# The first four attention tiles' outputs are turned on chip by TensorE, without a way through DRAM

**Profiler page.** How to read it: one execution, slowest core, us unless ns; L and a number is a source line. 1 busy time by engine, 2 the same in 40 slices (tenths; PEclk the granted TensorE clock), 3 DMA queues, 4 the chain that set the end, 5 groups by cost and what they waited for, 6 DMA issues and landing times.

```text
span 742.3 us, 12094 instructions
## 1 busy us (share of the span) xinstructions
PE 710.6 (96%) x4426; PEld 596.0 (80%) x4426; DVE 397.2 (54%) x666; ACT 269.3 (36%) x417; POOL 216.0 (29%) x200
## 2 busy tenths in 40 slices
PE   6629999999999999999999999999999999999997
PEld 4528778877888878878888788888899999999997
DVE  4446665543444334434343444356776666666663
ACT  1124433422342224222332224354544444444443
POOL 5824552333325430455033501000121111111110
PEclk8559999999999999999999999999999999999999
DMA  8643562022312222132202310021000000000000
GB/s 190 225 128 86 160 177 82 9 76 76 99 51 66 82 74 74 24 111 84 78 0 74 85 57 32 0 72 44 1 21 22 21 23 25 25 22 21 21 23 33
DMA packets 33322, 47.75 MB, mean 64 GB/s; under 512 B 3344, under 2 KB 24976, under 8 KB 33296
## 3 DMA queue, kind: packets, MB, share of 16 engines
q1 hardware_dynamic: 30992, 41.11, 19.8%
q10 hardware_dynamic: 2304, 6.29, 2.6%
HBM read 37.95 MB, written 9.44 MB: 64 GB/s over the span
## 4 chain that ended last, share of the span: by engine, by line
PE 92%; DMA 3%; DVE 1%; ACT 1%; issue 0%; SPq 0%; POOL 0%; POOLq 0%; ACTq 0%
PE ps L742 17%; PE ps L743 16%; PE ps L744 16%; PE ps L845 13%; PE ps L884 9%; PE ps L888 4%; PE ps L763 3%; PE ps L871 3%; PE ps L783 3%; DMA x_heads<-y_heads 2%; PE ps L733 2%; PE ps L734 2%; PE ps L737 2%; PE ps L789 2%; PE ps L779 2%
## 5 line engine op out<-in xcount | busy, mean ns | idle before, releaser
L455 ACT ACTIVATE relu<-ps 128x512 f32<-128x512 f32 x96 | 57.2, 596 | 192.8 <-PE ps L744 186.0
L632 DVE SCALAR_TENSOR_TENSOR ps<-ps,relu 128x512 f32<-128x512 f32 x96 | 67.2, 700 | 101.9 <-ACT relu L455 101.9
L365 POOL TENSOR_TENSOR attn<-ident,ruk 128x512 f32<-128x512 f32 x44 | 45.0, 1044 | 234.4 <-DVE ruk L596 234.4
L743 PE MATMUL ps<-xT_lo,win_hi 128*128 128x512 f32 x270 | 105.3, 390 | 0.0
L742 PE MATMUL ps<-xT_hi,win_hi 128*128 128x512 f32 x270 | 105.3, 390 | 0.0
L744 PE MATMUL ps<-xT_hi,win_lo 128*128 128x512 f32 x270 | 105.2, 390 | 0.0
L742 PE MATMUL ps<-g_hi,wout_hi 128*128 128x512 f32 x252 | 102.4, 406 | 0.0
L744 PE MATMUL ps<-g_hi,wout_lo 128*128 128x512 f32 x252 | 98.5, 391 | 0.0
L743 PE MATMUL ps<-g_lo,wout_hi 128*128 128x512 f32 x252 | 98.4, 391 | 0.0
L845 PE MATMUL ps<-win_hi,xs 128*128 128x512 f32 x288 | 83.0, 396 | 0.0
L392 POOL TENSOR_TENSOR rstd<-var,minus_half 128x1 f32<-128x1 f32 x24 | 13.2, 550 | 238.3 <-DVE var L688 238.3
(11 more groups left out here) (132 smaller groups left out, 1206.0 us busy)
## 6 DMA issues: line engine op xcount, KB each, us to landing
rkv<-tok SPq DMA_DIRECT2D x22, 576.0 KB, 5.3
rkT<-rk SPq DMA_DIRECT2D x44, 192.0 KB, 3.3
x_heads<-y_heads SPq DMA_DIRECT2D x48, 96.0 KB, 4.4
xT<-x_heads SPq DMA_DIRECT2D x24, 192.0 KB, 2.5
out<-rkv SPq DMA_DIRECT2D x24, 192.0 KB, 1.9
x2T<-w_in ACTq DMA_DIRECT2D x8, 384.0 KB, 6.0
x2T<-w_out ACTq DMA_DIRECT2D x8, 384.0 KB, 6.0
rkT<-w_in SPq DMA_DIRECT2D x3, 512.0 KB, 3.8
```

The costliest lines, as they stand in the source:

```text
L365: nc.gpsimd.tensor_tensor(attn_of(i, j)[half], ident[:].unsqueeze(1).to_broadcast([P, PAIRS, C]), sums[:, half].unsqueeze(2).to_broadcast( ...
L455: nc.scalar.activation(relu[:], ps[:, HB0 + f % 2], ACT.Relu).then_inc(relu_done, 1)
L632: nc.vector.scalar_tensor_tensor(out=square, in0=square, scalar=0.0, in1=relu[:], op0=ALU.max, op1=ALU.mult).then_inc(square_done, 1)
L743: nc.tensor.matmul(out_ap, w_hi, x_lo, start=False, stop=False)
```

**Starting point.**

| what | value |
|---|---|
| median of 3 runs | 742.04 us (740.05 to 742.47) |
| profiled execution, its time | 744.02 us |
| span of its profile | 742.3 us |
| mean granted TensorE clock | 0.975 |
| TensorE busy | 710.6 us, 96% |
| VectorE, ScalarE, POOL busy | 397.2, 269.3, 216.0 us |
| TensorE busy, 40 to 50 us | 0.00 us, granted clock 0.52 |
| TensorE busy, 50 to 56 us | 3.81 us, granted clock 0.50 |
| TensorE busy, 56 to 60 us | 4.00 us, granted clock 0.83 |
| TensorE busy, 60 to 75 us | 15.00 us, granted clock 1.00 |
| end of the second tile's scaling (VectorE, starts 12.82 us) | 14.07 us |

**Computes.**

```python
# decayed linear attention, r, k, v: (4, 8, 768, 48)
for t in range(S):
    cur = np.einsum('bhd,bhe->bhde', u[None] * kt, vt)
    y[:, :, t] = np.einsum('bhd,bhde->bhe', rt, state + cur)
    state = w[None, :, :, None] * state + np.einsum('bhd,bhe->bhde', kt, vt)
x = y.transpose(0, 2, 1, 3).reshape(3072, 384)
# first feed-forward, w_in (384, 2048), w_out (2048, 384)
h = np.maximum(x @ w_in, 0.0)
x = h * h @ w_out
# second feed-forward, w_in (384, 1024), w_out (1024, 384)
h = x @ w_in
sm = exp(h - max(h)) / (sum(exp(h - max(h))) + 1e-09)
solu = h * sm
ln = (solu - mean(solu)) / np.sqrt(var(solu) + 1e-06) * g_ln
out = ln @ w_out
```

**Patch.** For the four tiles of block 0 alone, the outputs are computed with tokens on partitions, copied to SBUF by ScalarE, turned by three transposes on TensorE and split straight from PSUM into `xT_hi` and `xT_lo`; nothing of them goes to `x_heads`. The diagonals of three of these tiles are made by ScalarE in eight activations each, the fourth's by POOL. The values v are loaded apart from r and k, u is loaded by ScalarE's queue, and the first weight chunks are issued by SyncE behind the tiles. The weight buffers become four instead of six. Groups of four filler products stand ahead of the early stages on TensorE, and six at the end. The states' products all go to one bank. Later tiles keep their way through `x_heads`.

```diff
-RAW_SLOTS = 6
+RAW_SLOTS = 4
 EPS_SUM, EPS_VAR = 1e-9, 1e-6
-WARM, WARM_TILE = 18, 1
+WARM, WARM_WAIT, WARM_LAST = 18, 4, 6
 POOL_SETUP = 7
-POWERS_DONE, SETUP = 12, 14
+POWERS_DONE, SETUP = 11, 13
...
-            return (0, 1, 3) if early(i) and j % 2 else (5, 6, 7)
-
-        def y_of(i, j):
-
-            bank = banks_of(i, j)[0]
-            return ps[0:KR, bank:bank + 2, 0:2 * C].rearrange("p a (b n) -> p b a n", b=2)
+            return ((5, 6), (0, 1), (2, 3), (5, 6))[j] if early(i) else (5, 6)
+
+        ADDED = ps[:, 7, 0:PAIRS * D]
...
+        def load_w1(engine, n):
+            m, c = W1_ORDER[n]
+            if n >= RAW_SLOTS:
+                engine.wait_ge(w1_hi_done, n - RAW_SLOTS + 1)
+                engine.wait_ge(w1_lo_done, n - RAW_SLOTS + 1)
+            engine.dma_start(raw(n), (w_in, w_out)[m][:, c * W1C:(c + 1) * W1C]).then_inc(ld_w1[n], 16)
...
-                sp.dma_start(rkv_of(i, j).rearrange("p a n -> p (a n)"),
-                             tok[bass.ds(i, 1)].rearrange("a p n -> (a p) n")).then_inc(ld_rkv[buffer], 16)
+                rows = tok[bass.ds(i, 1)].rearrange("a p n -> (a p) n")
+                n = 2 if early(i) else 3
+                sp.dma_start(rkv_of(i, j)[:, 0:n].rearrange("p a n -> p (a n)"), rows[:, 0:n * DM]).then_inc(
+                    ld_rkv[buffer], 16)
+
+            def load_v(j):
+                rows = tok[bass.ds(j, 1)].rearrange("a p n -> (a p) n")
+                sp.dma_start(rkv_of(j, j)[:, 2], rows[:, 2 * DM:]).then_inc(ld_v[j], 16)
...
-            sp.dma_start(u_all[:], u_row.partition_broadcast(P)).then_inc(ld_u, 16)
             sp.wait_ge(pool_ready, 1)
             load_tile(1, 1)
             sp.wait_ge(pool_ready, 2)
             load_tile(2, 2)
+            load_v(0)
             load_tile(3, 3)
+            for j in range(1, J):
+                load_v(j)
+            for n in range(RAW_SLOTS):
+                load_w1(sp, n)
...
                     load_next(a + 1, j - 2)
 
-            for j in range(J):
-                if j >= 2:
-                    load_next(1, j - 2)
-                move_heads(0, j)
+            for j in range(2):
+                load_next(1, j)
...
+            products(0, 0)
+            products(1, 1)
+            decayed(0, 0)
+            products(2, 2)
+            decayed(1, 1)
+            products(3, 3)
+            pool.wait_ge(diag_ready, 2 * J - 2)
+            pool.wait_ge(early_y_done, 1)
+            diagonal(3, 3)
+            decayed(2, 2)
+            decayed(3, 3)
...
+            act.dma_start(u_all[:], u_row.partition_broadcast(P)).then_inc(ld_u, 16)
...
-            act.wait_ge(ld_rkv[1], 16)
-            for n in range(RAW_SLOTS):
-                load_w1(n)
...
-            copy_y(0, 0)
-            for n in range(W1_EARLY):
-                copy_y(n + 1, n + 1)
-                w1_hi(n)
+                if not (isinstance(i, int) and i == J):
+                    act.wait_ge(y_stored, (i - J) * 32)
+                nc.scalar.activation(y_heads[0:KR], y_of(), ACT.Copy).then_inc(y_copied, 1)
+
+            def diagonal(j):
+                act.wait_ge(ruk_summed, j + 1)
+                if j == 0:
+                    act.wait_ge(pool_ready, POOL_SETUP)
+                for half in range(2):
+                    for q in range(PAIRS):
+                        h = 2 * q + half
+                        last = nc.scalar.activation(attn_of(j, j)[half][:, q], ident[:], ACT.Identity,
+                                                    scale=ruk[:, j, h:h + 1])
+                    last.then_inc(diag_ready, 1)
+
+            def early_copy(j):
+                act.wait_ge(early_y_done, j + 1)
+                nc.scalar.activation(early_y[j % 2], ps[:, banks_of(j, j)[0], 0:DM], ACT.Copy).then_inc(y_copied, 1)
+
+            def early_hi(j):
+                act.wait_ge(early_xT_done, j + 1)
+                nc.scalar.activation(xT_hi[:, :, j * C:(j + 1) * C],
+                                     ps[:, banks_of(j, j)[1], 0:DM].rearrange("p (k n) -> p k n", n=C),
+                                     ACT.Copy).then_inc(xT_hi_done, 1)
+
+            diagonal(0)
+            diagonal(1)
+            early_copy(0)
+            early_hi(0)
+            diagonal(2)
+            early_copy(1)
+            early_hi(1)
+            w1_hi(0)
+            early_copy(2)
+            early_hi(2)
+            w1_hi(1)
+            early_copy(3)
+            early_hi(3)
+            w1_hi(2)
...
-            xT_split(0)
...
+            def early_lo(j):
+                here = slice(j * C, (j + 1) * C)
+                dve.wait_ge(xT_hi_done, j + 1)
+                nc.vector.tensor_tensor(xT_lo[:, :, here], ps[:, banks_of(j, j)[1], 0:DM].rearrange("p (k n) -> p k n", n=C),
+                                        f32(xT_hi[:, :, here]), ALU.subtract).then_inc(xT_lo_done, 1)
+
             scale(1)
             sum_ruk(0, 0)
+            scale(2)
             mask(0, 0)
-            for j in range(1, J):
-                if j + 1 < J:
-                    scale(j + 1)
-                sum_ruk(j, j)
-                mask(j, j)
-                update_state(j - 1, j - 1)
-            update_state(J - 1, J - 1)
-            for n in range(W1_EARLY):
-                w1_lo(n)
-            xT_split(0)
+            sum_ruk(1, 1)
+            scale(3)
+            mask(1, 1)
+            sum_ruk(2, 2)
+            early_lo(0)
+            sum_ruk(3, 3)
+            mask(2, 2)
+            update_state(0, 0)
+            early_lo(1)
+            mask(3, 3)
+            update_state(1, 1)
+            w1_lo(0)
+            early_lo(2)
+            update_state(2, 2)
+            early_lo(3)
+            update_state(3, 3)
+            w1_lo(1)
+            w1_lo(2)
...
+                elif j == 3:
+                    pe.wait_ge(xT_lo_done, 1)
...
+            def update(i, j):
                 pe.wait_ge(k_dec_ready, i + 1)
-                heads = [(half, c, b, 2 * (2 * c + b) + half) for b in range(2) for half in range(2) for c in range(2)]
+                if early(i) and j >= 1:
+                    pe.wait_ge(state_ready, j)
                 for q in range(PAIRS):
                     for half in range(2):
                         h = 2 * q + half
-                        nc.tensor.matmul(ps[half * HB:half * HB + D, banks[2], q * D:(q + 1) * D], k_dec[:, h, 0:D],
-                                         rkv_of(i, j)[:, 2, h * D:(h + 1) * D], start=True, stop=True,
-                                         skip_group_check=True)
+                        last = nc.tensor.matmul(ADDED[half * HB:half * HB + D, q * D:(q + 1) * D],
+                                                k_dec_of(i, j)[:, h, 0:D], rkv_of(i, j)[:, 2, h * D:(h + 1) * D],
+                                                start=True, stop=True, skip_group_check=True)
+                return last
+
+            def early_outputs(j):
+                a, bank = attn_of(j, j), banks_of(j, j)[0]
+                pe.wait_ge(ld_v[j], 16)
+                pe.wait_ge(masked, 2 * j + 2)
+                for h in range(H):
+                    last = nc.tensor.matmul(ps[:, bank, h * D:(h + 1) * D], a[h % 2][:, h // 2],
+                                            rkv_of(j, j)[:, 2, h * D:(h + 1) * D], start=True, stop=True)
+                last.then_inc(early_y_done, 1)
+
+            def early_transposes(j):
+                pe.wait_ge(y_copied, j + 1)
+                for k in range(KT):
+                    last = nc.tensor.transpose(ps[:, banks_of(j, j)[1], k * C:(k + 1) * C],
+                                               early_y[j % 2][:, k * P:(k + 1) * P], ident[:])
+                last.then_inc(early_xT_done, 1)
...
+            def filled(stage, j, n=WARM_WAIT):
+                warm(4, n)
+                stage(j)
+
             scores(0, 0)
-            for j in range(1, J):
-                scores(j, j)
-                if j == 1:
-                    pe.wait_ge(k_decay_ready, 1)
-                outputs(j - 1, j - 1)
-            outputs(J - 1, J - 1)
+            filled(lambda j: scores(j, j), 1)
+            filled(lambda j: scores(j, j), 2)
+            filled(early_outputs, 0)
+            filled(early_transposes, 0)
+            filled(early_outputs, 1)
+            filled(early_transposes, 1)
+            update(0, 0).then_inc(att_done, 1)
+            filled(lambda j: scores(j, j), 3)
+            filled(early_outputs, 2)
+            update(1, 1).then_inc(att_done, 1)
+            filled(early_transposes, 2)
+            filled(early_outputs, 3)
+            update(2, 2).then_inc(att_done, 1)
+            early_transposes(3)
+            update(3, 3).then_inc(att_done, 1)
+            warm(4, WARM_LAST)
```

More of the change, by code:

```diff
@@ L109, in build @@
         w_col = sb("w_col", [P, 2, PAIRS])
-        ruk = sb("ruk", [P, 2, H])
+        ruk = sb("ruk", [P, J, H])
         gcol = sb("gcol", [P, FT2])
@@ L153, in loaded, with k_dec_of @@
```

(102 more changed lines are left out.)

**Effect.** Change in run time: -1.6%.

The changed kernel takes 728.43 us (median of 4 runs, 727.64 to 730.14) against 742.05 us for the kernel before (median of 4, 740.05 to 742.47). The ratio of the two is estimated at 0.984, with a 95% interval of 0.9818 to 0.9861, which is 11.8 us; the medians are 13.6 us apart, a quotient of 0.9816. These four runs of the kernel before lay high: in the experiments its medians were 740.43 and 740.89 us. So the gain is known only as 12 to 14 us. The forecast was 727.5 us.

What follows compares the result with a forecast made beforehand. The prediction took TensorE to bound the kernel, busy from about 52 us on. It summed 742.0 - 14.7 (earlier start) - 2.2 (clock) + 2 (late weight loads) = 727.1, rounded up to 727.5 us, range 723 to 733.

Steps and rivals of the forecast that it cites:

- The main cause: Ahead of block 0: four tiles' round trips through DRAM delay TensorE's first feed-forward product to 52.20 us; on-chip work replaces them.
- An earlier start of 14.7 us, to 37.5 us: Start of block 0: VectorE and TensorE in turn set it, 25 us after the second tile's arrival at about 12 us.
- The clock, 2.2 us: First products of block 0: with fillers they start at full speed instead of 0.43 us each, saving another 2.2 us.
- Fillers hold the clock; if they did not, the start would be near 47 us: Early tiles on TensorE: should fillers fail, TensorE alone sets the start, with ten fillers of four products taking 17 us.
- Two us off for weight chunks that come late with four buffers: Block 0's weight loads: a chunk issued in one 4.1 us slot is wanted in the next; late ones cost 2 us.
- The way to a slower kernel: Twelve later chunks take over 6 us each; ScalarE holds slots, 24 us in all, ending at 751 us; slower chance 0.04.
- The profile as the start of the sum: Whole kernel: the sum began from 742.0 us, with the feed-forward's first product at 52.20 us in the profiled chain.

**Why the prediction was right, and which of its steps were not.**

**The main cause held.** The prediction laid the gain to the round trip of four tiles through DRAM, which ended the wait of TensorE ahead of block 0. With that trip alone taken out of the kernel before, 740.43 us became 731.97 us: 8.5 of the 11.8 us that the whole change is worth by its ratio, 0.984, or of 13.6 us by the medians. In the kernel before, the fourth tile's outputs are done at 39.2 us and their data is ready to be split only at 51.4 us (48.6 to 49.1 us in two other executions with the same way through DRAM). Its chain shows what fills the 12 us:

```profile
37.62 3.74 DMA x_heads<-y_heads
41.38 0.40 SPq L281
...
43.28 0.43 SPq L275
43.75 5.12 DMA x_heads<-y_heads
...
51.42 0.64 ACT xT_hi L448
```

The tiles share one buffer of outputs, so the fourth tile's copy waits for the third's store until 41.4 us. Its own store starts only at 43.75 us, since SyncE first issues a load back and three loads for the next block. Then come the store, 5.12 us, and the load back, 2.51 us. A second buffer, or the store issued ahead of those three loads, would have been a smaller repair of a part of this; it was not tried. On the chains of two executions the early stores of 96 KB took 3.4 to 8.6 us, the first and longest right behind the input loads, and the last load of 192 KB back 2.4 to 2.5 us. The Trainium skill (DMA: Bandwidth & Descriptors, Latency and other measured facts) lays most of a DMA's fixed cost to the receipt from the target memory, HBM being the slowest, and says that it shrinks with lighter load. The trace agrees that stores are longer beside more traffic: in the profiled execution with 38 fillers three of them took 6.60, 3.36 and 5.36 us while the DMA engines were busy for 0.79, 0.63 and 0.72 of the time. That it is the receipt, no run here shows.

**The whole sum.** I had 742.0 - 14.7 (earlier start) - 2.2 (clock) + 2 (weight loads) = 727.1 us, rounded up to 727.5. The time fell inside the range, but by terms that missed in opposite ways:

- *An earlier start of 14.7 us, to 37.5 us.* It was 13.2 us, to 39.02 us. I had let VectorE and TensorE in turn set it, and counted 25 us from the second tile's arrival at about 12 us. In the trace that tile is being scaled at 10.82 us, and 28.2 us pass from there. From 25 us on TensorE alone sets the start, but for one copy of 0.50 us, and 5.87 us of its chain are fillers, which I had counted for the clock but not as work.
- *The clock, 2.2 us.* The two traces give 2.7 us: from the start of block 0 to the first scores in it 10.88 us before and 8.15 us after. With nothing but 38 fillers put into the wait of the kernel before, the clock gained 1.9 us (738.96 against 740.89 us). The term held.
- *Fillers hold the clock; if they did not, the start would be near 47 us.* They held it, at 1.00 from 20 us on, so the 47 us, a sum with the fillers at the low clock, was not put to the test. With the fillers left out the clock stayed at 0.50 and the changed kernel took 731.70 us; block 0 began at 41.0 us, as the 5.87 us of fillers went too.
- *Two us off for weight chunks that come late with four buffers.* This step failed. ScalarE did wait 13.0 us for them (7.9 + 5.1), yet from the first attention scores inside block 0 to the end both kernels need the same 679.2 us, and TensorE was busy without a gap from 39 to 110 us of the changed kernel. The term should have been nothing. The way to a slower kernel, chunks of over 6 us that hold ScalarE and cost 24 us, did not come: they landed in a median of 3.6 and 3.3 us.
- *The profile as the start of the sum.* 52.20 us came from an execution of 744.02 us, 2 us above the median of its kernel. Its first store took 8.55 us, against 6.60 us in an execution of 737.1 us span that differs up to there in nothing. The measured parts, 13.2 + 2.7, give the 15.9 us between the two spans and not the 13.6 us between the medians. My 2 us for the weights happened to stand where these 2 us belong, and with a start that came 1.5 us later than forecast and a clock worth 0.5 us more, 727.5 landed within 1 us of the measured 728.43 us. That closeness is luck.

**What else carries the gain.** The tiles' own rate is the limit once the trip is gone. With all early diagonals back on POOL, in its old order, the changed kernel took 731.81 us, with u, v and the first weight chunks loaded in the old order 730.46 us, without fillers 731.70 us, against 728.43 us. By the ratios these three parts are some 2.8, 2 and 3 us, each with an interval that overlaps that of the whole change; the profiled spans make them 4.6, 1.1 and 3.7 us. With the trip's 8.5 us they add up to more than 11.8 us. So they overlap, or the turn on chip takes some of it back: on the chain it shows as a copy of 0.50 us and three transposes of 0.55 us for the last tile. How much of the difference is which was not measured. That they overlap is seen in one case: with the diagonals on POOL, TensorE waited, its granted clock fell to 0.68 from 20 to 30 us, and the fillers no longer held it.

**What to carry to other kernels.**

Where a few early tiles go through DRAM only to change their layout and everything waits for the last of them, turning them on chip pays even if it adds work to three engines; first look which engine sets the tiles' rate behind the trip, as it will be the next limit (POOL here: with the trip alone left out, its work stood on the chain up to 34.9 us). An engine's wait for loads is a cost only if the bounding engine waits in turn, which a cut of both traces at one same instruction shows (here 679.2 us behind it in all eight kernels that were profiled). When the part that is removed is a chain of DMAs, take its length from more than one execution, or hold the profiled one's time against the median first.

**What the runs showed of the hardware that was not expected.**

- TensorE can be busy and keep its low clock. Without fillers it was busy 8.84 of 10 us and then 10.00 of 10 us, with scores, outputs of 48 columns and transposes, at a granted clock of 0.50, its 1.2 GHz level; with fillers of 512 columns between the same stages it was busy 9.54 and 9.91 us at 1.00, 2.4 GHz. Without fillers the products of block 0 took 0.43 us at first and 0.23 us only from 44.79 us on. The Trainium skill (TensorE: Matmul & The Clock Gate, What's actually happening) has it that the default state is throttled and activity releases it. The trace agrees in that the products of block 0 ended the low clock, but it also shows the 20 us of work before them at 0.50.
- Extra work can pay for itself: with 5.87 us of fillers on the chain the kernel was about 3 us faster, and a tile's outputs took 1.72 instead of 3.58 us.
- A store of 96 KB from the same place in the program took 8.55 us in one execution and 6.60 us in another. The kernel before spread over 738.8 to 743.1 us in 26 runs; with 52 fillers that outlasted the trip's end it lay between 740.3 and 741.1 us in 10. This fits a trip whose length varies from run to run and sets the start, but which part of it varies was seen in two traces only.
